# Splitting the first expert's weights on GpSimd and VectorE, and holding back the second head's loads

### What does this kernel compute?

```python
q_pool = q.reshape(B, H, S // 2, 2, D).mean(axis=3)       # B 2, H 8, S 1152, D 64
scores = scale * np.matmul(q_pool, k.transpose(0, 1, 3, 2))
scores = scores - np.max(scores, axis=-1, keepdims=True)
attn = np.exp(scores)
attn = attn / (np.sum(attn, axis=-1, keepdims=True) + 1e-09)
x = np.matmul(attn, v)            # then to (1152 tokens, 512)
# first mixture: 4 experts, each on every token (w1 512x1024, w2 1024x512)
for e in range(4):
    h = np.maximum(x @ w1[e], 0.0)
    out += p[:, e:e + 1] * (h @ w2[e])
# second mixture: 8 experts, each token to the one with the largest
# normalised logit, times that expert's probability
h = np.maximum(x[mask] @ w1[e], 0.0)
out[mask] = gate_w[mask, None] * (h @ w2[e])
```

### What was edited?

The head of the loads waits: K and Q of head 1 are issued only once those of head 0 have landed. GpSimd, no longer ScalarE, copies K of head 0. In the last pair GpSimd makes all four parts of `w1h`; VectorE makes parts 0 and 1 of `w1l`, one and a half tiles earlier than before, and GpSimd makes parts 2 and 3. The first `up_tile` no longer waits for VectorE's last copy out of a score bank (`a_out2`), the second does. The warm-up matmuls at the start fall from 28 to 23.

```diff
-WARM = 28
+WARM = 23
-EARLY_PARTS = {7: range(0, 2), 8: range(2, 4)}
+EARLY_LO = {6: range(0, 1), 7: range(1, 2)}
+EARLY_SPLIT = 2
@@ block.sync
             load_k(0, 0)
+            sp.wait_ge(S["kq_in0"], 64)
             load_kq(1, 1)
@@ block.tensor, up_tile
                     if c == 0 and f == 0:
-                        pe.wait_ge(S["w1_lo"], DT * e + d + 1)
+                        if isinstance(e, int) and e == 0 and d >= EARLY_SPLIT:
+                            pe.wait_ge(S["w1_rest"], d - EARLY_SPLIT + 1)
+                        else:
+                            pe.wait_ge(S["w1_lo"], DT * e + d + 1)
@@ block.tensor
             pe.wait_ge(S["exp_ready"], TPP * PAIRS)
+            up_tile(0, 0, 0)
             pe.wait_ge(S["a_out2"], TPP * PAIRS)
-            for f in range(2):
-                up_tile(0, 0, f)
+            up_tile(0, 0, 1)
             times_v(PAIRS - 1, 1)
@@ block.scalar
-            act.wait_ge(S["kq_in0"], 64)
-            copy(KT[0][:], rawK[0][:]).then_inc(S["k_hi"], 1)
...
-                if j == PAIRS - 1 and k in EARLY_PARTS:
-
-                    act.wait_ge(S["k_lo"], NH)
-                    act.wait_ge(S["q_lo"], NH)
-                    act.wait_ge(S["s_ready"], TPP * PAIRS)
-                    weights_hi(0, 1, EARLY_PARTS[k])
@@ block.vector
                 if g + 2 < TPP * PAIRS:
                     max_tile(g + 2)
+                if j == PAIRS - 1 and k in EARLY_LO:
+                    weights_lo(0, 1, EARLY_LO[k])
...
                 take_a(g)
                 if k == TPP - 1:
                     rinv_pair(j)
-                if j == PAIRS - 1 and k in EARLY_PARTS:
-                    weights_lo(0, 1, EARLY_PARTS[k])
...
+            dve.wait_ge(S["w1_rest"], DT - EARLY_SPLIT)
+            dve.sem_inc(S["w1_lo"], DT - EARLY_SPLIT)
             expert_lo(0, first=True)
@@ block.gpsimd
+            pool.wait_ge(S["kq_in0"], 64)
+            pool.tensor_copy(KT[0][:], rawK[0][:]).then_inc(S["k_hi"], 1)
             pool.wait_ge(S["k_lo"], 1)
             prep_k(1, 1)
             prep_q(1, 1)
...
                 if j + 1 < PAIRS:
                     prep_k(2 * j + 2, 0)
                     prep_q(2 * j + 2, 0)
+                else:
+                    pool.wait_ge(S["k_lo"], NH)
+                    pool.wait_ge(S["q_sum"], NH)
+                    for d in range(DT):
+                        pool.wait_ge(S[f"raw1_in{d}"], 16)
+                        pool.tensor_copy(w1h[:, d, :], raw1[:, d, :]).then_inc(S["w1_hi"], 1)
                 if j:
                     split_x(j - 1)
...
+            pool.wait_ge(S["q_lo"], NH)
+            pool.wait_ge(S["s_ready"], TPP * PAIRS)
+            for d in range(EARLY_SPLIT, DT):
+                pool.wait_ge(S["w1_hi"], d + 1)
+                pool.tensor_tensor(w1l[:, d, :], raw1[:, d, :], w1h[:, d, :].bitcast(F32), ALU.subtract) \
+                    .then_inc(S["w1_rest"], 1)
             spread_pair(PAIRS - 1)
```

More of the change, by code:

```diff
@@ L261, in attention_moe_moe_kernel @@
             gate_copied dest_copied dest_set o2_free""".split()
+        names += ["w1_rest"]
         names += [f"raw{w}_in{d}" for w in (1, 2) for d in range(DT)]
```

### What does the profiler show before the change?

The page is one execution under the profiler, slowest core; times in us unless marked ns, Lnnn a source line. Parts: engine busy times, 40 slices in busy tenths (PEclk is TensorE's granted clock), DMA queues, the critical chain, the costliest instruction groups (busy, mean ns, idle before and its releaser), DMA issues.

```text
span 894.3 us, 13134 instructions
## 1 busy us (share of the span) xinstructions
PE 839.8 (94%) x4716; PEld 717.2 (80%) x4717; DVE 398.5 (45%) x646; ACT 315.7 (35%) x514; POOL 208.4 (23%) x179
## 2 busy tenths in 40 slices
PE   7999999999979999999999999999997089999996
PEld 7787778787858998898989998898986068878885
DVE  3775857676763413321414213321413312696235
ACT  3555656564642412220303112220315012675233
POOL 5845865595321000000000000000000501232012
PEclk9999999999989999999999999999998579999998
DMA  8834334342442202110112002110000531596410
GB/s 203 273 85 121 79 86 114 94 106 67 122 131 95 95 1 95 32 64 1 34 61 94 0 0 94 38 58 1 1 1 0 190 140 47 178 330 235 146 42 19
DMA packets 30105, 79.83 MB, mean 89 GB/s; under 512 B 4007, under 2 KB 4007, under 8 KB 30064
## 3 DMA queue, kind: packets, MB, share of 16 engines
q1 hardware_dynamic: 26944, 69.99, 25.7%
q0 software_dynamic: 2960, 8.68, 3.0%
q10 hardware_dynamic: 160, 0.59, 0.3%
HBM read 69.52 MB, written 10.78 MB: 90 GB/s over the span
## 4 chain that ended last, share of the span: by engine, by line
PE 86%; DMA 3%; DVE 3%; POOL 2%; issue 2%; ACT 2%; SPq 0%; POOLq 0%; DVEq 0%; ACTq 0%
PE L L409 23%; PE L L466 23%; PE ring L385 8%; PE scores L350 8%; PE L L581 8%; PE L L555 7%; PE ring L364 5%; PE scores L373 1%; DMA xr<-sorted_rows 1%; DVE negmax L787 1%; POOL sorted_rows L1132 1%; ACT a L612 1%; PE L L563 1%; DMA rawQ<-in_qT 1%; DMA out<-o,destc 1%
## 5 line engine op out<-in xcount | busy, mean ns | idle before, releaser
L409 PE MATMUL L<-xTh,w1h 128*128 128x384 f32 x384 | 129.7, 338 | 6.1 <-DVE w1l L750 6.1
L409 PE MATMUL L<-xTh,w1l 128*128 128x384 f32 x384 | 129.5, 337 | 0.0
L409 PE MATMUL L<-xTl,w1h 128*128 128x384 f32 x384 | 129.4, 337 | 0.0
L658 ACT ACTIVATE hh<-L 128x384 fp32r<-128x384 f32 x96 | 46.6, 491 | 201.3 <-PE L L409 201.3
L466 PE MATMUL L<-w2h,hh 128*128 128x512 f32 x288 | 114.3, 397 | 0.0
L466 PE MATMUL L<-w2h,hl 128*128 128x512 f32 x288 | 113.8, 395 | 0.0
L466 PE MATMUL L<-w2l,hh 128*128 128x512 f32 x288 | 113.7, 395 | 0.0
L886 DVE SCALAR_TENSOR_TENSOR hl<-L,hh 128x384 fp32r<-128x384 f32 x96 | 52.9, 557 | 123.7 <-ACT hh L658 123.3
L1132 POOL DMA_INDIRECT sorted_rows<-acc,posi x9 | 10.7, 1186 | 414.3 <-DVE posi L976 411.9
L612 ACT ACTIVATE a<-scores,negmax 128x1152 f32<-128x1152 f32 x72 | 87.9, 1221 | 37.2 <-DVE negmax L787 37.2
L787 DVE TENSOR_REDUCE negmax<-scores 128x1 f32<-128x1152 f32 x72 | 97.2, 1350 | 3.2 <-PE scores L350 3.0
(11 more groups left out here) (169 smaller groups left out, 1355.8 us busy)
## 6 DMA issues: line engine op xcount, KB each, us to landing
raw<-in_v SPq DMA_DIRECT2D x48, 512.0 KB, 6.0
raw<-in_w SPq DMA_DIRECT2D x32, 512.0 KB, 5.2
rawK<-in_kT SPq DMA_DIRECT2D x32, 288.0 KB, 4.7
rawQ<-in_qT SPq DMA_DIRECT2D x30, 288.0 KB, 5.9
sorted_rows<-filler SPq DMA_DIRECT2D x19, 257.0 KB, 6.0
V<-in_vr SPq DMA_DIRECT2D x16, 288.0 KB, 3.1
xr<-sorted_rows POOLq DMA_DIRECT2D x15, 257.0 KB, 3.0
rawQ<-in_qT ACTq DMA_DIRECT2D x2, 288.0 KB, 6.5
```

What stands on the lines that cost most here:

```text
L409: last = pe.matmul(L1[i % L1_BANKS][:, 0:CW], w[:, d, wf], x[:, cols], start=(n == 0), stop=(n == 3 * DT - 1))
L658: act.activation(hh[c % 2][:, f, :], L1[i % L1_BANKS][:, 0:CW], ACT.Relu) \
```

### How fast was the old version?

| what | before |
|---|---|
| time, median of 3 | 897.13 us |
| time of the profiled execution | 895.97 us |
| span of its profile | 894.3 us |
| TensorE matmul (PE) busy | 839.8 us, 94% |
| VectorE (DVE) busy | 398.5 us, 45% |
| ScalarE (ACT) busy | 315.7 us, 35% |
| GpSimd (POOL) busy | 208.4 us, 23% |
| TensorE in the chain that ended last | 86% of the span |

### What was predicted before the run?

The prediction took TensorE to bound the kernel at both places changed, idling there only for other engines. From 897.1 us, less 8.2 us at the end of attention, plus 2.5 us at the start: 891.4 us, range 888.0 to 894.8 us.

### Did it help?

About level: a run takes 0.49% less time than it did.

| | before | after |
|---|---|---|
| time, median of 5 runs each | 896.82 us | 892.18 us (891.57 to 893.15) |
| ratio, 95% interval | | 0.9951 [0.9939, 0.9963] |
| time of the profiled execution | 895.97 us | 892.18 us |
| span of its profile | 894.3 us | 890.2 us |
| scores of tile 4 begin | 23.59 us | 26.09 us |

A forecast was written before the change was run, and what follows sets the result against it.

The forecast's parts named there:

- The end: End of attention: TensorE goes from transposes to first expert without standing or clock drop, about 8.2 us won.
- The 0.7 us given back: Last transposes of attention: VectorE's second remainder delays TensorE by about 0.7 us.
- GpSimd's remainders: End of attention: GpSimd's two remainders take about 2.5 us each and are ready near 255.5 us.
- The start: Start of the kernel: later gate of tile 4 and possible half clock cost about 2.5 us.
- the landing: Start: head 1, issued only after head 0, lands near 15.5 us, moving tile 4's gate back 1.5 us.
- The 1 us for the clock after the wait: Tile 4's scores: TensorE waits some 3.5 us and may come back at half clock, 1 us more.
- Head 0 lands earlier: Start: head 0 no longer shares the DMA and should land 1 to 2 us before 9.2 us.
- the early first tile buys nothing: Start: TensorE arrives earlier but waits longer for head 1's low Q at tile 4, so no gain.

The follow-up runs named there:

- the end of the change alone: The first expert's halves as in the change, with the kernel before's start (no hold on head 1's loads, ScalarE copies K of head 0, 28 warm-up matmuls): 889.96 us.
- The start alone: Kernel before plus only the hold on head 1's loads, GpSimd's copy of head 0's K and 23 warm-up matmuls: 899.64 us, ratio 1.0039.

### Why was the prediction right?

The prediction was 891.4 us, and the kernel took 892.18 us. Its two halves were a gain at the end of attention and a smaller loss at the start.

**The end: right, and the main cause of the outcome.** The prediction said that VectorE's remainders of w1, done between its last copies, kept TensorE standing for 6.14 us and threw it to half clock for 2.7 us more, and that 0.7 us would be given back: 8.2 us won (6.1 - 0.7 + 2.7 is in fact 8.1). With the end of the change alone the kernel took 889.96 us instead of 896.3 us, and the last multiplication by V began 8.35 us earlier. The change's own profile has no stand and full clock there; from the start of the last three tiles' transposes (254.29 us before, 256.90 us after) to that multiplication it is 17.6 us before and 9.0 us after, 8.6 us less. The parts were also shown singly. With TensorE's stand filled by dummy matmuls its two tiles took 4.4 us instead of 7.14 us: 2.7 us are the clock's in the trace, as counted beforehand, though the time fell by only 1.7 us. With the two remainders that VectorE keeps put back late in its order, 1.9 us of standing returned, and the time rose by 1.4 us. Moving TensorE's wait alone won 1.9 us; putting that wait back in the new arrangement cost 1.0 us, not clear of noise. Moving the high halves from ScalarE to GpSimd alone left a stand of 5.7 us, so ScalarE's copies were not what TensorE waited for. The 0.7 us given back measured 0.5 us: the last transpose began 4.55 us after the first of the last three tiles' (256.90 to 261.45 us), against 4.07 us before (254.29 to 258.36 us).

**GpSimd's remainders: right in effect, short in size.** 2.5 us each was forecast; they took 5.65 us for two, 2.8 us each, with VectorE's first remainder beside them. With no remainder on VectorE beside them the two took 4.66 us, 2.3 us each. VectorE paid too: 2.15 us beside GpSimd and 1.22 us without. The Trainium skill, "GPSIMD Engine Reference", Key points, has GpSimd share its SBUF interfaces with VectorE and names contention with VectorE instructions that have two SBUF inputs. The trace agrees, with these four numbers. It cost nothing here, since GpSimd was done at 258.7 us and its parts were first needed about 1 us into the tile that began at 261.48 us.

**The start: sign and size right, its make-up partly wrong.** The prediction gave 2.5 us, 1.5 us because head 1 would land later and 1 us because TensorE would come back at half clock after a longer wait. The start alone, put into the kernel before, took 899.64 us against 896.3 us, 3.3 us slower; taken out of the changed kernel it gave 2.2 us. With only the hold on head 1's loads taken out of the change the kernel took 888.9 us, 3.3 us less. The mis-sized term is the landing: head 1 landed at 16.44 us instead of 13.96 us, 2.5 us later and not 1.5 us. Over all profiles it landed at 16.05 to 16.44 us with the hold and at 13.78 to 14.59 us without. The prediction's step "Issued only after head 0, head 1 lands near 15.5 us by my estimate" left out that almost nothing moves between the last byte of head 0 and the first of head 1; the trace has the DMA engines nearly idle from 7.4 to 9.8 us (share 0.12 and then 0.00, against 1.03 and 1.02 before). The Trainium skill, "DMA: Bandwidth & Descriptors", Anatomy of one DMA, gives a DMA on GpSimd's path a fixed cost of about 2 us, most of it completion. The loads here are not issued by GpSimd, and no run here measures that path; about half of their hole of 2.4 us lies before the waiting engines go on at 8.6 us, and half after.

The 1 us for the clock after the wait is real, but doesn't come in every execution. In the changed kernel's profile TensorE waited 1.99 us, not "some 3.5 us", and the clock stayed full from 24 to 30 us; the half clock came earlier, in tiles 0 to 2 (mean 0.59 from 12.7 to 24 us), where TensorE had time because tile 4 was not ready. With the same start in the kernel before, TensorE waited 3.42 us and then ran at half clock for a time (mean 0.72 from 24 to 30 us), just as forecast, and that cost 1.3 us on the way from tile 4's scores to the last transposes. With 44 warm-up matmuls the wait was 3.56 us, with half clock after it, and the time, 891.82 us, was the same within the intervals. So in the profiled execution a landing term 1 us too small and a clock term 1 us too large cancelled, which is luck.

**Head 0 lands earlier: less than forecast.** 1 to 2 us were forecast and 0.6 us measured in this pair of profiles. Over all profiles head 0 landed at 8.59 to 8.75 us with the hold and at 8.56 to 9.43 us without, so even that is not clear of the spread between executions. GpSimd's copy of K took 1.65 us beside VectorE, where ScalarE's had taken 1.16 us. That the early first tile buys nothing was right.

**What no term covered.** In the profiles the change wins 8.6 - 2.6 = 6.0 us up to the last multiplication by V; 1.9 us of it is lost in the part of the program that follows the computing of the token positions, which is 201.8 us long against 199.9 us. Nearly all of the loss lies ahead of TensorE's transposes of the second tile of token rows (36.1 us after the positions are ready, against 34.25 us). Over all the kernels here that part was 199.6 to 203.6 us long with unchanged instructions. Whether the change itself lengthens it is not settled.

### What carries over to other kernels?

When TensorE stands at the seam of two stages, look for bulk work that an engine has queued between its last small, needed copies; moving half of it to an idle engine and the rest into that engine's own pause, with one of TensorE's waits moved behind its first tile, won 6.3 us of 896.3 us. Before serialising loads to hasten the first one, follow the second one's chain to its first use: the completion of one load and the start of the next left the DMA engines nearly idle for 2.4 us here, and the later gate was the one that counted. Where the first matmuls run ahead of a gate, shorten the chain to the gate and not the matmuls: more warm-up matmuls won nothing (891.82 against 892.18 us), while head 1 prepared in another order, by ScalarE and GpSimd together, opened the gate 1.45 us earlier and, with the old start and the new end, gave 887.03 us against 889.96 us.

### What did the runs show of the hardware?

- A two-input subtraction of 128x1024 floats took VectorE 1.22 us with GpSimd idle and 2.15 us beside GpSimd doing the same; GpSimd's took 2.3 us with no such subtraction on VectorE and 2.8 us beside it.
- With a load held back until the one ahead of it had landed, the DMA engines' share was 0.12 for 1.2 us and 0.00 for 1.2 us more; without the hold it was 1.03 and 1.02 in the same stretches.
- A kernel's start does not fix when the clock is granted. In five profiles with the start of the kernel before, the mean clock from 12.7 to 24 us was 0.59, 0.85, 0.85, 0.85 and 1.00. Where the clock fell after TensorE's wait for tile 4 (mean 0.72 from 24 to 30 us, in four profiles, after waits of 2.20, 2.92, 3.42 and 3.56 us), the way from there to the last transposes took 231.9 to 232.0 us; in the other ten profiles, where it stayed full, 230.6 to 230.8 us. After another wait of 2.20 us it did not fall.
- In one execution a stand of 1.3 us was followed by half clock (mean 0.71 over the next 5.8 us), while in another stands of 0.58 and 1.36 us with three matmuls between them were not.
- GpSimd's first scatter began 1.1 us after its input in most kernels and 3.3 us in one whose GpSimd program was only longer by four copies some 450 us earlier; that kernel was 3.2 us slower. The cause is not known.
